# Opening of a delta-rule and MLP kernel: earlier key scores, x loaded in pieces, last evacuations on two engines

## The edit

In round 0 the key scores of round 1 (K2 and K3) go to places directly after the merge and around the first values, and the root of round 1 goes behind the second values. The third low part ("lo", 3) moves one place forward in tile 0; round 1's chain is merged into the places 9 to 29 of tile 0, where it was 16 to 31. The x of tile 0 is loaded in two halves of columns, each after its result store; later tiles load it in three pieces of rows, with a semaphore each. GpSimd's first scaling waits for the fourth step of the inverse. The outputs of the second MLP are evacuated by ScalarE (even) and VectorE (odd), each when its own accumulation is done, and stored one by one.

```diff
...
@@ -155,14 +156,14 @@
 
         def chain(r):
             more = r + 1 < NR
-            out = [("X", r), ("T", r)]
             if r:
+                out = [("X", r), ("T", r)]
                 out += [("K", 2 * r + 2), ("K", 2 * r + 3), ("root", r + 1)] if more else []
                 for s in (2 * r, 2 * r + 1):
                     out += [("Q", s), ("R", s), ("V", s), ("Y", s), ("S", s)]
                 return out
-            return out + [("lo", 0), ("V", 0), ("K", 2), ("lo", 1), ("Y", 0), ("S", 0), ("Q", 1), ("R", 1), ("lo", 2),
-                          ("K", 3), ("root", 1), ("V", 1), ("Y", 1), ("S", 1)]
+            return [("X", 0), ("T", 0), ("K", 2), ("V", 0), ("K", 3), ("lo", 0), ("Y", 0), ("S", 0), ("lo", 1), ("Q", 1),
+                    ("R", 1), ("lo", 2), ("V", 1), ("root", 1), ("Y", 1), ("S", 1)]
 
         def feed(t):
             out = []
@@ -190,10 +191,10 @@
         for t in range(NR):
             steps = feed(t)
             if t == 0:
-                for i, n in ((3, 3), (9, 4), (15, 5), (21, 6)):
+                for i, n in ((2, 3), (9, 4), (15, 5), (21, 6)):
                     steps.insert(i, ("lo", n))
             if t + 1 < NR:
-                begin, end = (16, 31) if t == 0 else (2, 27)
+                begin, end = (9, 29) if t == 0 else (2, 27)
                 steps = merged(steps, chain(t + 1), begin, end) + [("x", t + 1)]
             if t + 1 == NR:
                 for n in range(NW2):
@@ -336,13 +337,19 @@
                                          src[rows, g].bitcast(F32).rearrange("d (n b) t -> d n (b t)", b=NB)
                                          ).then_inc(st_y, 16)
 
+            def x_first(j):
+                sp.wait_ge(st_y, N_ST * (j + 1))
+                cols = slice(NG * P * j, NG * P * j + NG * P)
+                sp.dma_start(x_hi[:, :, cols].bitcast(F32), xh_v[:, :, cols]).then_inc(ld_x0, 16)
+                sp.dma_start(x_lo[:, :, cols].bitcast(F32), xl_v[:, :, cols]).then_inc(ld_x0, 16)
+
             def x_load(t):
                 sp.wait_ge(st_y, N_ST * 2 * (t + 1))
-                if t:
-                    sp.wait_ge(h_p, NF * t)
+                sp.wait_ge(h_p, NF * t)
                 cols = slice(t * TT_, t * TT_ + TT_)
-                sp.dma_start(x_hi[:, :, :].bitcast(F32), xh_v[:, :, cols]).then_inc(ld_x, 16)
-                sp.dma_start(x_lo[:, :, :].bitcast(F32), xl_v[:, :, cols]).then_inc(ld_x, 16)
+                for k in range(KM):
+                    sp.dma_start(x_hi[:, k, :].bitcast(F32), xh_v[:, k, cols]).then_inc(ld_x[k], 16)
+                    sp.dma_start(x_lo[:, k, :].bitcast(F32), xl_v[:, k, cols]).then_inc(ld_x[k], 16)
 
             def x2_store(t):
                 sp.wait_ge(xo_set, t * KM + KM)
@@ -356,9 +363,9 @@
                 sp.dma_start(z_raw[t % 2][:, :, :], x2_v[:, :, t * TT_:t * TT_ + TT_]).then_inc(ld_z[t % 2], 16)
 
             def out_store(t):
-                sp.wait_ge(yo_set, t * NSUB + NSUB)
                 res = x_out[:, :].rearrange("p (s m) -> p s m", s=NSUB)
                 for s in range(NSUB):
+                    sp.wait_ge(yo_set[s % 2], NSUB // 2 * t + s // 2 + 1)
                     j, g = s // 2, s % 2
                     for b in range(NB):
                         sp.dma_start(out_v[t, NB * g + b, j], res[CK * b:CK * b + CK, s, :]).then_inc(st_out, 16)
@@ -393,7 +400,9 @@
                     if i + 2 < NS:
                         qb_load(i + 2)
                     y_store(i)
-                elif what == "x":
+                    if i < 2:
+                        x_first(i)
+                elif what == "x" and i:
                     x_load(i)
                 elif what == "weights2" and i == 0:
                     sp.wait_ge(st_y, N_ST * NS)
@@ -436,6 +445,7 @@
 
             for what, i in plan:
                 if what == "Q" and i == 0:
+                    pool.wait_ge(inv_step, 4)
                     scaled_values(0)
                 elif what == "S" and i + 1 < NS:
                     scaled_values(i + 1)
@@ -572,17 +582,17 @@
             def high2(i):
                 ae.wait_ge(max_set, 2 * i + 2)
                 if i >= 2:
-                    ae.wait_ge(acc2_p, i - 1)
+                    ae.wait_ge(acc2_p, NSUB * (i - 1))
                 copy(act_hi[:, i % 2, :], act[:, i % 2, :]).then_inc(hh_set, 1)
 
             def output(t):
-                ae.wait_ge(acc2_p, NF2 * t + NF2)
                 if t:
                     ae.wait_ge(st_out, 16 * NSUB * NB * t)
                 else:
                     ae.wait_ge(st_x2, 16 * NR)
-                for s in range(NSUB):
-                    copy(x_out[:, DM * s:DM * s + DM], acc2[s][:, 0:DM]).then_inc(yo_set, 1)
+                for s in range(0, NSUB, 2):
+                    ae.wait_ge(acc2_p, NSUB * (NF2 * t + NF2 - 1) + s + 1)
+                    copy(x_out[:, DM * s:DM * s + DM], acc2[s][:, 0:DM]).then_inc(yo_set[0], 1)
 
             hid2 = [att[0], att[1], att[2], hid[0]]
             acc2 = [acc[0], acc[1], acc[2], hid[1]]
@@ -806,7 +816,17 @@
                 elif what == "split":
                     split(0)
 
+            def output(t):
+                if t:
+                    ve.wait_ge(st_out, 16 * NSUB * NB * t)
+                else:
+                    ve.wait_ge(st_x2, 16 * NR)
+                for s in range(1, NSUB, 2):
+                    ve.wait_ge(acc2_p, NSUB * (NF2 * t + NF2 - 1) + s + 1)
+                    nc.vector.tensor_copy(x_out[:, DM * s:DM * s + DM], acc2[s][:, 0:DM]).then_inc(yo_set[1], 1)
+
             hid2 = [att[0], att[1], att[2], hid[0]]
+            acc2 = [acc[0], acc[1], acc[2], hid[1]]
             for i in range(NF2 * NR):
                 a = act[:, i % 2, :]
                 for j in (1, 2):
@@ -820,9 +840,12 @@
                     split(i // NF2 + 1)
                 ve.wait_ge(hh_set, i + 1)
                 if i >= 2:
-                    ve.wait_ge(acc2_p, i - 1)
+                    ve.wait_ge(acc2_p, NSUB * (i - 1))
                 nc.vector.tensor_tensor(act_lo[:, i % 2, :], a, act_hi[:, i % 2, :].bitcast(F32),
                                         ALU.subtract).then_inc(hl_set, 1)
+                if i and i % NF2 == 0:
+                    output(i // NF2 - 1)
+            output(NR - 1)
 
         @block.tensor
         def _(pe):
...
@@ -1060,7 +1084,8 @@
                 pe.wait_ge(hl_set, i + 1)
                 if f == 0:
                     if t:
-                        pe.wait_ge(yo_set, NSUB * t)
+                        pe.wait_ge(yo_set[0], NSUB // 2 * t)
+                        pe.wait_ge(yo_set[1], NSUB // 2 * t)
                     else:
                         pe.wait_ge(xo_set, NR * KM)
                         pe.wait_ge(relu_set, NF * NR)
@@ -1068,7 +1093,7 @@
                     cols = slice(P * s, P * s + P)
                     last = split_product(acc2[s][:, 0:DM], act_hi[:, i % 2, cols], act_lo[:, i % 2, cols],
                                          wo_hi[:, f, :], wo_lo[:, f, :], f == 0, f == NF2 - 1)
-                last.then_inc(acc2_p, 1)
+                    last.then_inc(acc2_p, 1)
 
             pe.wait_ge(w2_lo_set, NW2)
             for i in range(NF2 * NR + 1):
```

More of the change, by code:

```diff
@@ L133, in build @@
         y_p, yh_set, yl_set, st_y = sem("y_p"), sem("yh_set"), sem("yl_set"), sem("st_y")
-        ld_x = sem("ld_x")
+        ld_x0, ld_x = sem("ld_x0"), [sem(f"ld_x_{k}") for k in range(KM)]
         h_p, relu_set, g_set, gh_set, gl_set = sem("h_p"), sem("relu_set"), sem("g_set"), sem("gh_set"), sem("gl_set")
@@ L142, in build @@
         h2_p, max_set, hh_set, hl_set = sem("h2_p"), sem("max_set"), sem("hh_set"), sem("hl_set")
-        acc2_p, yo_set, st_out = sem("acc2_p"), sem("yo_set"), sem("st_out")
+        acc2_p, st_out = sem("acc2_p"), sem("st_out")
+        yo_set = [sem("yo_even_set"), sem("yo_odd_set")]
         SUB = BLK // 2
@@ L984, in hidden @@
                 t, f = i // NF, i % NF
-                if f == 0:
-                    pe.wait_ge(ld_x, 32 * t + 32)
                 if i == 0:
+                    pe.wait_ge(ld_x0, 64)
                     pe.wait_ge(w_lo_set, KM)
@@ L992, in hidden @@
                 for k in range(KM):
+                    if f == 0 and t:
+                        pe.wait_ge(ld_x[k], 32 * t)
                     last = split_product(hid[i % 2][:, :], w_in_hi[:, k, cols], w_in_lo[:, k, cols],
```

## The program it belongs to

```python
# q, k, v: (4, 8, 768, 48); beta: (4, 8, 768)
k_n = k / (norm(k) + 1e-6)
for t in range(S):
    y[t] = q[t] @ state
    state = state + beta[t] * outer(k_n[t], v[t] - k_n[t] @ state)
x = y as (3072, 384)
x = relu(x @ w_in) ** 2 @ w_out                       # 384 -> 2048 -> 384
out = max(x @ w1, x @ w2, x @ w3) @ w_out2            # 384 -> 768 -> 384
```

## Baseline

| | before |
|---|---|
| median of 3 runs | 945.91 us (944.47 to 946.11) |
| profiled execution | 947.5 us, span 945.7 us |
| mean granted TensorE clock | 0.977 |
| PE busy | 856.3 us (91%) |
| DVE busy | 467.0 us (49%) |
| ACT busy | 324.7 us (34%) |
| POOL busy | 157.2 us (17%) |
| PE's longest waits | 38.6 us for DVE `tx` (the first inverse), 11.4 us for the x load, 7.8 us for ACT `vr` |

### Profiler output for the unedited kernel

One profiled execution on the slowest core, in us unless ns is written; L12 is line 12 of the kernel. 1 busy time (PEld: TensorE's weight loads), 2 busy tenths in 40 slices (PEclk: granted clock), 3 DMA queues, 4 the chain that ended last, 5 costly groups with the idle time before them and its releaser, 6 DMA issues.

```text
span 945.7 us, 22265 instructions
## 1 busy us (share of the span) xinstructions
PE 856.3 (91%) x9916; PEld 716.7 (76%) x9916; DVE 467.0 (49%) x641; ACT 324.7 (34%) x535; POOL 157.2 (17%) x114
## 2 busy tenths in 40 slices
PE   3055598999999999999999999999999999999996
PEld 3054487788877878788878887888888888888885
DVE  5985996884886288538831111213223232323221
ACT  3321243345434443443343345642121212221211
POOL 1000231232332132213222223330000000000000
PEclk9997798999999999999999999999999999999998
DMA  9415301451225132403230218002020202010001
GB/s 285 137 46 146 96 2 43 128 169 35 80 61 167 35 99 73 134 19 103 80 124 19 69 38 320 12 1 100 1 67 1 67 1 53 15 31 3 17 18 33
DMA packets 46384, 69.21 MB, mean 73 GB/s; under 512 B 4560, under 2 KB 29008, under 8 KB 45904
## 3 DMA queue, kind: packets, MB, share of 16 engines
q1 hardware_dynamic: 46288, 67.78, 24.0%
HBM read 48.89 MB, written 18.87 MB: 72 GB/s over the span
## 4 chain that ended last, share of the span: by engine, by line
PE 85%; DVE 6%; DMA 4%; issue 2%; SPq 1%; ACT 1%; POOL 1%; POOLq 0%; ACTq 0%; DVEq 0%
PE att L830 31%; PE hid L830 28%; PE acc L830 25%; DMA x_lo<-x_lo_scratch 2%; DVE gb L619 1%; POOL act_lo L434 1%; SPq L335 1%; DMA ka<-in_k_t 1%; DMA w_raw<-in_w 1%; DVE rw L662 1%; DVE tb L666 1%; DVE rw L691 1%; DMA x_lo_scratch<-y_lo 0%; DVE tt L712 0%; ACT act_hi L450 0%
## 5 line engine op out<-in xcount | busy, mean ns | idle before, releaser
L434 POOL TENSOR_TENSOR act_lo<-act,act_hi 128x512 fp32r<-128x512 f32 x96 | 136.6, 1423 | 383.7 <-ACT act_hi L450 383.7
L450 ACT ACTIVATE act_hi<-act 128x512 fp32r<-128x512 f32 x132 | 83.3, 631 | 247.8 <-DVE act L818 143.7
L830 PE MATMUL hid<-x_hi,w_in_hi 128*128 128x512 f32 x288 | 118.6, 412 | 13.3 <-DMA x_lo<-x_lo_scratch 13.3
L830 PE MATMUL acc<-act_hi,w_out_hi 128*128 128x512 f32 x288 | 117.1, 407 | 1.7 <-POOL act_lo L434 1.1
L830 PE MATMUL hid<-x_lo,w_in_hi 128*128 128x512 f32 x288 | 114.9, 399 | 0.0
L830 PE MATMUL hid<-x_hi,w_in_lo 128*128 128x512 f32 x288 | 114.5, 398 | 0.0
L830 PE MATMUL acc<-act_hi,w_out_lo 128*128 128x512 f32 x288 | 112.5, 391 | 0.0
L830 PE MATMUL acc<-act_lo,w_out_hi 128*128 128x512 f32 x288 | 112.4, 390 | 0.0
L818 DVE TENSOR_TENSOR act<-att,act 128x512 f32<-128x512 f32 x54 | 37.3, 692 | 141.7 <-PE att L830 141.7
L509 ACT ACTIVATE act<-hid 128x512 f32<-128x512 f32 x96 | 57.4, 597 | 140.1 <-PE hid L830 137.5
L830 PEld LDWEIGHTS hid<-x_hi,w_in_hi 128*128 128x128 f32 x288 | 55.5, 193 | 27.7 <-DMA x_lo<-x_lo_scratch 15.2
(11 more groups left out here) (115 smaller groups left out, 1461.4 us busy)
## 6 DMA issues: line engine op xcount, KB each, us to landing
kb<-in_k_t SPq DMA_DIRECT2D x24, 192.0 KB, 3.3
qb<-in_q_t SPq DMA_DIRECT2D x24, 192.0 KB, 3.4
bv<-in_v_tok SPq DMA_DIRECT2D x12, 384.0 KB, 3.1
kn<-in_k_tok SPq DMA_DIRECT2D x12, 384.0 KB, 3.3
x_hi_scratch<-y_hi SPq DMA_DIRECT2D x48, 96.0 KB, 2.5
x_lo_scratch<-y_lo SPq DMA_DIRECT2D x48, 96.0 KB, 2.2
x_hi<-x_hi_scratch SPq DMA_DIRECT2D x6, 768.0 KB, 4.4
x_lo<-x_lo_scratch SPq DMA_DIRECT2D x6, 768.0 KB, 6.0
```

The source lines that it names most:

```text
L434: nc.gpsimd.tensor_tensor(act_lo[:, i % 2, :], act[:, i % 2, :], act_hi[:, i % 2, :].bitcast(F32), ALU.subtract).then_inc(gl_set, 1)
L450: return nc.scalar.activation(dst, src, ACT.Copy, scale=scale)
L830: return nc.tensor.matmul(dst, lhsT, rhs, start=start, stop=stop)
```

## Measured

Slower: a run takes 0.78% more time than it did.

The changed kernel takes 955.32 us (median of 6 runs, 953.15 to 957.33), the kernel before 947.88 us in the 6 runs that stand against it (944.47 to 952.15). The ratio is 1.0078, 95% interval 1.0044 to 1.0111: slower by about 7.4 us. The profiled execution took 953.15 us with a span of 951.3 us, 5.6 us more than the profiled span before.

The account below looks back on a forecast made before the run. The prediction took TensorE to bound the kernel from 105.3 us, with VectorE's inverse of round 1 just in time. Terms +9.7, +2, about -2 and -1 were netted to +8.5, giving 954 us, 80% range 945 to 960.

Parts of the forecast that it names:

- The rival: Tile 0: earlier key scores let round 1's inverse end by 123 us, so nothing stalls: 939.5 us; chance of faster 0.10.
- Stall and work behind it: Round 1's product in tile 0: stall of some 13 us, product 2.5 us earlier, 12.2 us more work behind it: +9.7 us.
- Clock: TensorE after the stall: half to all of the opening's 3 us extra for 27 matmuls comes again, +2 us.
- End: After the last matmuls: evacuation on two engines with earlier stores gives back about 2 us.
- Later x loads: Starts of later tiles: loading x in pieces gives back 1 us.

## Review

### Why the prediction was right

The prediction said 954 us, slower by 8.5, and the changed kernel takes 955.32 us against 947.88 (ratio 1.0078, interval 1.0044 to 1.0111).

**The main cause.** In tile 0 the product of round 1 was moved from behind 15 steps of nine matmuls to behind 9, while VectorE's inverse of round 1, which the product needs, begins only 3.3 us earlier (norms at 96.41 us, 99.69 before). TensorE stands for 14.48 us in front of the product. Shown from three sides (stalls from one profiled execution each, each ratio against the executions of the kernel before that stand with it):

| kernel | steps ahead of the product | inverse, norms to `tx` | stall | time |
|---|---|---|---|---|
| before | 15 | 99.69 to 138.15 us | none | 947.88 us |
| changed | 9 | 96.41 to 134.31 us | 14.48 us | 955.32 us, 1.0078 of before |
| before, the new places alone | 9 | `tx` ends at 136.79 us | 12.65 us | 959.63 us, 1.0157 of before |
| changed, old places | 15 | 98.46 to 139.10 us | 6.36 us | 944.74 us, 0.9985 of before |
| changed, without the second half of round 1's inverse | 9 | `tx` ends at 123.70 us | 0.31 us | 939.49 us, 0.9933 of before |

The new places alone cost more than the whole change; the old places take the loss away; and with the new places kept, a shorter inverse takes it away too. So the loss comes neither from the place by itself nor from the rest of the change: the product stands in front of an inverse that is not over.

**The rival: an inverse that is over by 123 us thanks to the earlier key scores.** It was given 939.5 us. Its condition failed, and its price was about right: with the second half of round 1's inverse left out the stall fell to 0.31 us and the time to 939.49 us. The condition failed because VectorE's order puts norms and inverse behind the last state update of round 0 and two weight parts, whenever the key scores are there. That update came 1.6 us earlier (92.14 against 93.74 us; the prediction had put it within 1 us). With the old order of round 0 in the changed kernel the update came at 93.52 us, the norms again behind two weight parts at 97.79, the stall was 14.06 us and the time 954.53 us: no gain of the earlier scores shows in the time.

**The terms of the sum**, by the two profiled executions:

- Stall and work behind it: the product was to come 2.5 us earlier with 6 steps of 2.04 us more behind it, +9.7. It came 4.5 us earlier (134.46 against 138.95): +7.7. The norms began at 96.41 us, where 98 was said, and the inverse took 37.9 us for 38.5. TensorE was there at 119.98 us, not 123, which changed only the length of its wait.
- Clock: +2 was said, from the slow start of the opening, where 27 matmuls had cost 3 us extra. Measured is +4.1: the product, the step and the merge behind the stall took 3.78, 4.14 and 2.75 us where they took 2.14, 2.26 and 2.14. The measure taken counted only hidden steps; here the product and the merge ran slowly too. A stall of 6.36 us, with the old places, cost nearly as much, 3.8 us. The clock also fell where half of the inverse was left out and the stall was 0.31 us, so the stall is not the only thing that can bring it down.
- End: -2 was said, -2.7 measured (from the last matmul to the end of the span 5.95 us, 8.64 before; the last matmul had ended at 937.06 us, not 936.5 as the prediction read). ScalarE and VectorE empty the last banks together, and the stores start before the last matmul ends.
- Later x loads: -1 was said, -3.8 measured at one tile start (1.9 us of wait, and 27 matmuls in 6.12 instead of 8.04 us). Whether the loads in pieces brought it is open: with x loaded as before and only the places changed, later waits for x were 0.5 us in all.

Together 7.7 + 4.1 - 2.7 - 3.8 = 5.3 us, and the spans of these two executions differ by 5.6. The rest of tile 0 hides differences that nearly cancel, +0.6 us in all: TensorE has 3.9 us of gaps there that the profile gives as issue, 0.4 before, while the kernel before waits 1.5 us longer for loads and other engines and has a stretch at a granted clock of 0.56 (155 to 160 us). The medians differ by 7.4; the two differences lie within the spread of runs of 4 to 8 us.

The mechanism was right, and the closeness of the number is in part luck. The forecast's own terms add up to 8.7, not the 8.5 it gave, and in these executions they came to 5.3: the clock, sized too low by 2.1 us, was offset by a stall term that was 2.0 too large, and the x load gave 2.8 us more than was said.

**Where the gain of the opening went.** The first hidden product starts 5.3 us earlier: 1.6 because round 0 ends earlier, the rest from a shorter wait for the last load of x (idle before it 7.7 us, 11.4 before). In the changed kernel with the old places it starts 4.8 us earlier than in the kernel before, and the time is only 0.15% less. There the product of round 1 starts when the inverse ends, at 139.25 us, no earlier than the 138.95 us of before; TensorE waits 6.36 us for it, and the slow matmuls behind the wait cost another 3.8 us. That inverse took 40.6 us, 38.5 in the kernel before, though 8 of GpSimd's low parts start within it in both: with TensorE started sooner they begin 7.9 us behind the norms instead of 11.9, and delay VectorE's products by 5.5 us in all instead of 3.1.

### What to carry to other kernels

When work is moved forward in a shared order, look for what its input waits for on the other engine: the stall is that engine's end less the arrival, and both can be worked out from rows of the trace before. A stage that ends just in time (0.8 us between `tx` and the product) has no room for fewer covering steps, and a faster start of the waiting engine turns into waiting until the input comes sooner. After a move forward, check that the instructions that feed it moved too, in the order of their own engine.

### What the runs showed of the hardware

VectorE's products of two tensors are held by GpSimd's low parts of the activations when they begin within one. In the changed kernel with the old places, a product of 128x72 elements took 1.35 us, and the same in the changed kernel, where none overlapped it, 0.23 us; it ended 0.10 us behind the GpSimd instruction. Reductions were not held: in the changed kernel one kept its 0.29 us within a low part, as lines of VectorE and GpSimd show:

```profile
105.78 0.29 DVE L676 TENSOR_REDUCE tb<-rw 128x16 f32<-128x128 f32 x1
106.10 1.06 DVE L672 TENSOR_TENSOR rw<-tb,gb 128x162 f32<-128x162 f32 x1
```

```profile
105.68 1.30 POOL L443 TENSOR_TENSOR act_lo<-act,act_hi 128x512 fp32r<-128x512 f32 x1 [5.95 <-ACT act_hi L460]
```

The Trainium skill, page "SBUF — State Buffer", section "Who interferes with whom", says that a VectorE instruction with two SBUF inputs contends with a GpSimd instruction that reads SBUF, over a pair of ports that one of them holds exclusively. The lines above agree: the reduction runs, the product of two tensors waits until the low part ends at 106.98 us and is done at 107.16.

TensorE's granted clock fell to 0.50 (1.2 of 2.4 GHz) not only behind the 14.48 us in which TensorE stood in front of the product, but also behind 128 matmuls of 32x32 with a gap of 1.23 us, after a stretch in which TensorE had been busy throughout at 1.00 (in the changed kernel without the second half of round 1's inverse); the next nine matmuls took 3.79 us. In the kernel before, where the same 128 matmuls had no gap, the clock stayed at 1.00 and the nine took 2.26 us. What made the gap of 1.23 us, which the profile lists as issue, stays open.
